# Splitting the gate arithmetic around the first expert slots, and loading the third slot before the remaining zero blocks

### What is the reference?

```python
# attention with a threshold: 4 batches x 8 heads, 576 rows, 64 wide
scores = scale * q @ k.T
scores = where(scores >= max(scores) - tau, scores, -1e9)
x = softmax(scores) @ v                       # -> 2304 rows x 512
# experts: each row goes to the best of 8
logits = (x / |x|) @ (emb / |emb|).T / moe_tau
e = argmax(logits); gate = softmax(logits)[e]
x = gate * (relu(x @ w1[e]) @ w2[e])          # 512 -> 1024 -> 512
# last layer: 512 -> 2048 -> 512
out = softplus(x @ w_in) @ w_out
```

### What does the change do?

`gates` is cut in two. `gates_a` (row numbers, norms, logits less their maximum) runs on VectorE ahead of the first slot's ReLU; `gates_b` (sums, reciprocals, the stores to `gate`) behind the second slot's `x_lo`. ScalarE takes the square root before its first ReLU and the exponential right after it. On SyncE the third slot's load is issued after zero block 2 alone, and the blocks 3 to 7 behind it.

```diff
@@ sync
-            for e in range(2, E):
-                tail(e)
+            tail(2)
             sp.wait_ge(s_ztail[2], 16)
             load(0, 0)
+            for e in range(3, E):
+                tail(e)
             sp.wait_ge(s_g, 1)
@@ scalar
             for c in range(2, CH):
                 sum_squares(nc, act, rt, XF, XR, square, B - 1, c)
+            gate_norm()
             relu(0)
+            gate_exp()
             h_hi(0)
-            gate_parts()
             x_hi(1)
@@ vector
             tables()
+            gates_a()
             relu(0)
             h_lo(0)
-            gates()
             x_lo(1)
+            gates_b()
```

More of the change, by code:

```diff
@@ L779, in y_out, with gate_norm, gate_exp @@
                 nc.scalar.activation(ys[p][:, :], y_ps[:, :], ACT.Copy).then_inc(s_yc, 1)
-            def gate_parts():
+            def gate_norm():
                 act.wait_ge(rt.s_sq, B * CH)
                 nc.scalar.activation(nrm[:, :, :], rt.ss[:, :, :], ACT.Sqrt).then_inc(s_nrm, 1)
+            def gate_exp():
                 act.wait_ge(s_lgs, 1)
@@ L982, in step, with gates_a @@
                         places(batch_at(i, 2), CH * i)
-            def gates():
+            def gates_a():
                 wide = [P, B * CH, E]
@@ L1012, in gates, with gates_b, flat @@
                                         ALU.subtract).then_inc(s_lgs, 1)
+            def gates_b():
+                def flat(t):
+                    return t.rearrange("p b c e -> p (b c) e")
                 dve.wait_ge(s_exp, 1)
```

### What does the profiler show before the change?

How to read it: one execution, slowest core, us unless ns; L and a number is a source line. 1 busy time by engine, 2 the same in 40 slices (tenths; PEclk the granted TensorE clock), 3 DMA queues, 4 the chain that set the end, 5 groups by cost and what they waited for, 6 DMA issues and landing times. The chain is left out here.

```text
span 1103.8 us, 18242 instructions
## 1 busy us (share of the span) xinstructions
PE 1049.4 (95%) x5792; PEld 841.5 (76%) x5793; DVE 605.6 (55%) x1227; ACT 558.6 (51%) x1031; POOL 524.8 (48%) x496
## 2 busy tenths in 40 slices
PE   4999999999997899999999996999999999999997
PEld 3777777777765688888888875787888788788886
DVE  5888888888866221212212124666565655656564
ACT  5888798898873222222222225555444444445454
POOL 7666787776636325744674461222223133132222
PEclk9999999999999899999999998999999999999999
DMA  3677243353235587678677851010100100010010
GB/s 108 174 230 229 74 116 80 78 188 82 69 116 187 208 267 245 231 273 324 215 270 266 311 200 59 1 29 10 39 20 20 38 10 29 1 39 20 1 39 20
DMA packets 59187, 135.62 MB, mean 123 GB/s; under 512 B 24296, under 2 KB 26344, under 8 KB 56304
## 3 DMA queue, kind: packets, MB, share of 16 engines
q0 software_dynamic: 14496, 84.94, 21.7%
q1 hardware_dynamic: 44624, 49.84, 15.2%
HBM read 76.83 MB, written 20.19 MB: 88 GB/s over the span
## 5 line engine op out<-in xcount | busy, mean ns | idle before, releaser
L1426 POOL TENSOR_TENSOR gl<-rc,gh 128x512 fp32r<-128x512 f32 (+1 forms) x80 | 92.9, 1183 | 297.5 <-ACT gh L1554 297.5
L1221 POOL TENSOR_TENSOR ring<-raw,ring 128x1024 f32 (+1 forms) x64 | 152.5, 2408 | 54.3 <-DMA ring<-raw 54.2
L853 DVE TENSOR_REDUCE nmx<-sc_ps 128x1 f32<-128x576 f32 x160 | 120.5, 753 | 41.5 <-PE sc_ps L462 41.2
L666 ACT ACTIVATE ering<-sc_ps,nmx 128x576 f32<-128x576 f32 x160 | 118.1, 738 | 14.9 <-DVE nmx L853 13.5
L1604 DVE TENSOR_SCALAR rc<-c_h 128x512 f32<-128x512 f32 (+1 forms) x80 | 51.0, 638 | 134.5 <-ACT ea L1541 132.7
L1457 PE MATMUL c_h<-c_xT,ring 128*128 128x512 f32 (+2 forms) x320 | 119.8, 375 | 3.1 <-DVE c_xT L1578 3.1
L461 PE MATMUL sc_ps<-khl,qhh 128*128 128x288 f32 x320 | 106.3, 347 | 16.4 <-POOL khl L1142 12.4
L1459 PE MATMUL c_h<-c_xT,ring 128*128 128x512 f32 (+2 forms) x320 | 119.9, 375 | 0.0
L1458 PE MATMUL c_h<-c_xT,ring 128*128 128x512 f32 (+2 forms) x320 | 119.5, 373 | 0.0
L1541 ACT ACTIVATE ea<-c_h 128x512 f32<-128x512 f32 (+1 forms) x80 | 44.5, 556 | 147.8 <-PE c_h L1459 147.8
L1472 PE MATMUL c_o<-ring,gh 128*128 128x512 f32 x288 | 115.2, 400 | 1.3 <-POOL gl L1426 1.3
(11 more groups left out here) (207 smaller groups left out, 2284.8 us busy)
## 6 DMA issues: line engine op xcount, KB each, us to landing
ring<-raw POOLq DMA_DIRECT2D x16, 2048.0 KB, 10.3
raw<-in_moe_w_dram POOLq DMA_DIRECT2D x14, 2048.0 KB, 9.8
q_in<-in_q_dram SPq DMA_DIRECT2D x64, 144.0 KB, 2.8
k_in<-in_k_dram SPq DMA_DIRECT2D x64, 144.0 KB, 3.0
xs<-rows_in SPq DMA_DIRECT2D x25, 256.0 KB, 4.1
slots_out<-ys SPq DMA_DIRECT2D x25, 256.0 KB, 4.8
v<-in_v_dram SPq DMA_DIRECT2D x32, 128.0 KB, 2.7
first<-in_moe_w_dram SPq DMA_DIRECT2D x2, 2048.0 KB, 11.8
```

Source lines behind the costliest of these rows:

```text
L666: nc.scalar.activation(flat(ering[g % 2]), halves(sc_ps[g % NS]), ACT.Exp, bias=nmx[:, g % 4, 0:1]).then_inc(s_e, 1)
L853: nc.vector.reduce_max(nmx[:, at, 0:1], halves(sc_ps[g % NS]), AX_XY, negate=True).then_inc(s_max, 1)
L1221: ins = nc.gpsimd.tensor_tensor(ring[:, bass.ds(side, 1), 2 * u + 1, w].rearrange("p o w -> p (o w)"), raw[u][:, w], ring[:, bass.ds(side, ...
L1426: nc.gpsimd.tensor_tensor(gl[:, fc % 4, 0:n], rc[fc % 2][:, 0:n], gh[:, fc % 4, 0:n].bitcast(F32), ALU.subtract).then_inc(s_gl, 1)
```

### What were the times without the change?

| | us |
|---|---|
| median of 3 runs (1104.72 to 1106.87) | 1105.81 |
| the profiled execution, its own time | 1105.42 |
| its span | 1103.8 |
| PE busy | 1049.4 (95%) |
| DVE / ACT / POOL busy | 605.6 / 558.6 / 524.8 |
| 340 to 362 us: PE busy, of 22.00 | 12.84 |
| 400 to 640 us: PE busy, of 240 | all of it |
| second slot's rows, issued 347.11: landed after | 2.8 |
| zero block 2, issued 348.23: landed after | 9.3 |
| weights on GpSimd's queue, 2 MB, issued 346.68: landed after | 12.1 |
| weights, 2 MB, issued 357.75: landed after | 11.5 |
| weights copied into the ring, 2 MB, issued 359.42: landed after | 15.0 |
| third / fourth slot's rows: landed after | 7.4 / 9.6 |

### What did the forecast say?

TensorE, running from hand-over to hand-over, was taken to bound the kernel, with SyncE's queue swallowing the gates' gain; rows -1 and clock +2.5 gave about +1 us, hence 1107.0 us, range 1098.5 to 1109.5.

### Faster or slower?

With the change the kernel takes 1109.99 us (median of 5 runs, 1109.25 to 1111.21); the kernel before, in the same comparison, 1104.93 us. The predicted time was 1107.0 us, "no change"; the measured one lies just above the top of the range, 1109.5 us. The profiled execution took 1109.43 us, its span is 1107.8 us (1103.8 us before).

What follows compares the result with a forecast made beforehand.

Steps and rivals of the forecast that it cites:

- The gates' gain at its place: Second slot's up projection starts at about 354.4 us instead of 362.56: 8.2 us idle plus 2.5 us clock, nearly 11 us.
- the queue of SyncE takes the gain back: Five zero blocks delay the fourth slot's load to about 375 us from 365.27; 10 us idle before its rows.
- The faster way out: Third zero block (zero block 2), no longer followed by five others, lands in 3 us: about 1098 us; faster, chance 0.29.
- the rows' term: Fourth slot's rows transposed at about 378 us instead of 378.90, entered in the sum as -1 us.
- the way to end slower: Five blocks wait for the weights' last byte: rows at 380, clock lost, 1109.5 us; slower, chance 0.30.
- the milder case: Weights hold the DMA engines until about 374 us, fourth slot's load at about 375: 1107 us; no change, chance 0.41.
- The clock itself: TensorE's clock falls again behind the 10 us idle before the fourth slot's rows, costing 2.5 us.
- -1 + 2.5: Forecast's sum at the fourth slot's rows: rows -1 us, clock lost again +2.5 us, taken as about +1 us.
- its own sum of 1.5: Rows' -1 us and the clock's 2.5 us together, which the forecast called about +1 us, hence 1107 us.

### Why the prediction had the mechanism right and the size too small

**The main cause.** The change is slower, by 4.0 us in the traces and 5.1 us between the medians, because SyncE now issues five zero blocks behind the third slot's load, and the fourth slot's load waits for all of them. The last landed at 375.9 us, that load left at 376.80 instead of 365.27, and TensorE stood still for 11.48 us ahead of the fourth slot's rows, where before it had not waited. With the gates moved and SyncE's order left as it was, the kernel took 1103.27 us against 1105.39 before (ratio 0.9981, 0.9971 to 0.9990). With SyncE's order alone it took 1108.13 us (1.0026). With both it took 1109.99 against 1104.93 (1.0039). The order therefore costs more beside the early gates than alone: it pins the fourth slot's rows at 379 to 380 us in either case, so that the gates' earlier start ends in that wait.

**The gates' gain at its place: right.** The forecast let the second slot's up projection start at 354.4 us; it started at 354.35 instead of 362.56. A cast that took 9.25 us beside GpSimd's weight splitting took 0.16 us ahead of it. The part of the gates that still runs beside the splitting shows the same: a 128x20 scalar operation, which takes 0.16 us away from the splitting (the same form at 342.82), took 2.65 us, from 354.30 to 356.95, and the splitting ended at 356.91; that lay off the path. The Trainium skill, "SBUF — State Buffer", section "Who interferes with whom", says that VectorE's copies, casts and scalar operations can share a port pair with GpSimd and that the later one blocks fully; the trace agrees that it is held, but not only for the one operation of GpSimd that it met: an operation of the splitting takes 2.4 us, and the cast was held through all four of them.

**That the queue of SyncE takes the gain back: right.** The forecast had the fourth slot's load at about 375 us and its rows at about 378, behind a 10 us idle that costs the clock again. Measured: 376.80, 379.88, 11.48 us, and a granted clock of 0.52 behind it. The faster way out that the forecast left open, a zero block 2 that lands in 3 us once no five others follow it, didn't come: it took 8.8 us, against 9.3 before.

**What failed is the size of the rows' term, and a term that was left out.** First, the rows: forecast 0.9 us earlier than before, measured 0.98 us later. The forecast let the last blocks, issued until 364, be through with the weights at 374; they took 12.8 to 14.0 us, and the last one landed at 375.9, 1.25 us behind the weights, whose copy landed at 374.65. The forecast had named this as the way to end slower, with 1109.5 us, and gave the milder case the main weight. Second, the sum had nothing for the hand-over behind a wait: the first matmul of the down projection came 1.25 us behind the start of the fourth slot's transposes instead of 0.35, which is 0.9 us. With the gates alone and with SyncE's order alone it was 1.25 us too, at full clock, so this is not the clock. The trace names nothing that TensorE waited for there; the kernel reads the slot's expert from a table at this place, but whether that read is the pause was not tried. The clock itself was no larger than forecast: 2.1 us (the down projection took 7.79 us instead of 5.69, at a granted clock of 0.52 for the first 6.12 us behind the wait) against 2.5. So -1 + 2.5 became +1.0 + 2.1 + 0.9 = 4.0 us, the difference of the spans. The forecast also rounded its own sum of 1.5 down to 1.

**Why the blocks are so late.** Between 369 and 371 us GpSimd's queue moved 47 packets with 0.77 MB and SyncE's 46 packets with 0.09 MB: one for one, but 16 KB against 2 KB, so SyncE's queue is left with about 45 GB/s. These are the two rows of that stretch in the profile with the change (queue, packets, MB, share of the 16 DMA engines):

```profile
q0 software_dynamic: 47, 0.77, 91.8%
q1 hardware_dynamic: 46, 0.09, 14.1%
```

The Trainium skill, "DMA: Bandwidth & Descriptors", section "Queues, rings and completion order", says that each DMA engine goes round its queues packet by packet; these rows agree. By that rule alone SyncE's queue would get one packet of two at all times; from 350 to 353 us, with zero block 2 issued at 347.97 and landed only at 356.8, it got 7 against 212, so the rule does not tell the whole. When one of the two weight transfers was moved away, the blocks landed at 372.4 instead of 375.9 and the kernel took 1105.79 us (ratio 1.0002). That bears out the weights as what holds them, but it gave 4 us where I expected 7 to 12: the one left over held the queue until 368.2 by itself.

**The blocks are not all of it.** With all blocks sent earlier, ahead of the weights, the fourth slot's load left at 363.13, but it took 12.8 us to land beside the same weights, and the kernel took 1105.73 us (1.0007). Even with SyncE's order of before TensorE waited 2.44 and 1.40 us for the third and the fourth slot's rows once the gates no longer hid them. The order of the change makes of these 3.8 us one wait of 11.5 us.

**What stays open.** The medians differ by 1 us more than the traced executions do, and only one execution of each was traced, so where that lies isn't shown. The traced execution with the order alone lost 1.6 us more than its first slots explain. With the gates alone the first slots gained 4.5 us in the trace, which was the fastest of ten executions (1101.16 us), and the median gained 2.1 us; where the rest goes was not tried.

### What carries over to other kernels?

Before a wait is taken away, look up what the next two waits behind it would be and when what they wait for lands: here the next one lay 14 us on, already hidden by the first, and what was put in its queue made it longer. Price a small transfer beside a 2 MB transfer on another queue nearer to the end of the large one than to the time it takes alone: with the change 256 KB took 2.6 to 3.0 us alone and 7.6 to 14.0 us beside the weights. Where idle time only moves, look whether the fall of TensorE's clock moves with it: here it stood at its lower level for 5.9 us behind the old wait (granted clock 0.50) and for about as long behind the new one (0.52). A wait can cost more than its length: here 0.9 us behind it, at full clock too.

### What did the runs show of the hardware that was not expected?

SyncE's issues themselves can slow down. With only the copy's 16 KB packets beside them, five block issues took 7.15 us instead of 4.76, and the issue of a 0.5 KB transfer 2.05 us instead of 0.54. With the change the last blocks landed later still (375.9 against 372.4 us) and the issues kept their pace, so a held queue alone doesn't explain it; the cause is open. SyncE's queue also moved almost nothing early in the weight transfers (4 packets against 178 from 361 to 363 us with the change), and about one for one only later (113 against 127 from 363 to 365 us). And behind a wait for rows, the matmul after the transposes came about 1.25 us behind their start in all five traces that had such a wait for the fourth slot, against 0.35 us without one.
